# Key-value products per head into an open PSUM state, with the decay moved into the token tables

### What does this kernel compute?

```python
gamma = 1.0 - 2.0 ** (-5.0 - np.arange(H, dtype=np.float32))
scale = 1.0 / np.sqrt(D)
state = np.zeros((B, H, D, D), dtype=np.float32)
for t in range(S):
    state = gamma[None, :, None, None] * state + np.einsum('bhd,bhe->bhde', k[:, :, t], v[:, :, t])
    y[:, :, t] = scale * np.einsum('bhd,bhde->bhe', q[:, :, t], state)
x = np.ascontiguousarray(y.transpose(0, 2, 1, 3)).reshape(B * S, H * D)
x = _moe_ref(x=x, **moe_kwargs)            # max(h,0) + alpha*min(h,0)
return _moe2_ref(x=x, **moe2_kwargs)       # a rational function of h
```

### What was edited?

The state stays in PSUM, one bank per sequence, and every unit's key-value product is added to it there, one matmul of 64 by 64 per head (8 in a unit). Nothing is decayed between units: instead the tables for q and k are multiplied from chunk to chunk (q by the decay of a chunk, k by its inverse), six tables kept in one PSUM bank. ScalarE copies the state's own blocks to SBUF (two copies of 64 rows by 256 elements per unit) into tiles whose other blocks were zeroed once. TensorE's key-values of u+1 come directly behind the outputs of u, ahead of the scores of u+1. A 256 KB load of the decay mask is replaced by a row spread over the partitions.

```diff
--- before.py
+++ after.py
@@ -18,6 +18,7 @@
 
 
 
+import math
 from contextlib import ExitStack
 
 import concourse.bass as bass
@@ -74,7 +75,7 @@
             probs = ab("probs", [P, 2, H * P])
             state = ab("state", [P, 2, DM])
             token_decay = ab("token_decay", [P, 2 * H])
-            chunk_decay = ab("chunk_decay", [P, DM])
+            decay_step = ab("decay_step", [P, 2 * H])
             ident = ab("ident", [P, P])
             mask = ab("mask", [P, P])
         w_high = sb("w_high", [P, HIGH_BLOCKS, 2, 2 * HB], F32R)
@@ -96,7 +97,8 @@
         one_eps = sb("one_eps", [P, 1])
 
         banks = [ctx.enter_context(nc.psum_tensor(f"bank{i}", [P, 512], F32)) for i in range(8)]
-        qT_ps, kT_ps, s_even_ps, s_odd_ps, kv_ps, y_ps = banks[:6]
+        qT_ps, kT_ps, s_even_ps, s_odd_ps, kv_even_ps, y_ps, kv_odd_ps = banks[:7]
+        kv_ps = (kv_even_ps, kv_odd_ps)
         acc_ps = banks[:4]
         h_ps = banks[6:8]
         babs = banks[4]
@@ -105,9 +107,10 @@
 
 
 
-        table_ps = banks[7][:, 0:2 * H]
-        q_table = table_ps[:, 0:H].unsqueeze(2).to_broadcast([P, H, D])
-        k_table = table_ps[:, H:2 * H].unsqueeze(2).to_broadcast([P, H, D])
+        table_ps = banks[7]
+
+        def table(c, half):
+            return table_ps[:, bass.ds(c * 2 * H + half * H, H)].unsqueeze(2).to_broadcast([P, H, D])
 
         def token_half(half):
             return slice(half * TT // 2, (half + 1) * TT // 2)
@@ -128,14 +131,15 @@
         v_loaded = [sem(f"v_loaded{i}") for i in range(2)]
         w_loaded = [sem(f"w_loaded{i}") for i in range(4)]
         table_made = sem("table_made")
+        step_made = sem("step_made")
         scaled = sem("scaled")
         transposed = sem("transposed")
         qkT_ready = sem("qkT_ready")
         scores_done = sem("scores_done")
         probs_ready = sem("probs_ready")
         kv_done = sem("kv_done")
-        state_summed = sem("state_summed")
-        state_ready = sem("state_ready")
+        state_zeroed = sem("state_zeroed")
+        state_copied = sem("state_copied")
         inter_done = sem("inter_done")
         y_done = sem("y_done")
         x_hi_ready = sem("x_hi_ready")
@@ -195,7 +199,8 @@
             load_qk(0, 1)
 
             sp.wait_ge(decay_loaded, 16)
-            sp.dma_start(chunk_decay[:, :], decay[:, 2 * H:2 * H + DM]).then_inc(decay_loaded, 16)
+            sp.dma_start(decay_step[:, :], decay[P - 1:P, 0:2 * H].to_broadcast([P, 2 * H])
+                         ).then_inc(decay_loaded, 16)
             for r in range(2):
                 load_in(w1_in, r, 2 * r)
                 load_out(w1_out, r, 2 * r)
@@ -261,13 +266,34 @@
                                      y_ps[:, :].rearrange("p (k t) -> p k t", k=KC),
                                      ACT.Copy).then_inc(x_hi_ready, 1)
 
+            def copy_state(u, r):
+
+                act.wait_ge(kv_done, u + 1)
+                if isinstance(u, int) and u < 2:
+                    act.wait_ge(state_zeroed, 1)
+                else:
+                    act.wait_ge(inter_done, u - 1)
+                for j in range(2):
+                    rows = slice(j * D, (j + 1) * D)
+                    last = nc.scalar.activation(
+                        state[rows, r, :].rearrange("p (k e) -> p k e", e=P)[:, :, rows],
+                        kv_ps[r][rows, 0:PAIRS * D].rearrange("p (k e) -> p k e", e=D), ACT.Copy)
+                last.then_inc(state_copied, 1)
+
             evac_T(0, 0)
             evac_T(1, 1)
-            with act.Fori(0, CHUNKS - 2) as c:
+            for u in range(2):
+                copy_state(u, u)
+                y_hi(u, u, u * S)
+                evac_T(u + 2, u)
+            with act.Fori(1, CHUNKS - 2) as c:
                 for r in range(2):
+                    copy_state(2 * c + r, r)
                     y_hi(2 * c + r, r, r * S + c * P)
                     evac_T(2 * c + (r + 2), r)
             for u in range(UNITS - 4, UNITS):
+                if u + 2 < UNITS:
+                    copy_state(u, u % 2)
                 y_hi(u, u % 2, u % 2 * S + u // 2 * P)
                 if u + 2 < UNITS:
                     evac_T(u + 2, u % 2)
@@ -359,17 +385,16 @@
 
         @block.vector
         def _(dve):
-            for r in range(2):
-                nc.vector.memset(state[:, r, :], 0.0).then_inc(state_ready, 1)
+            nc.vector.memset(state[:, :, :], 0.0).then_inc(state_zeroed, 1)
 
             def scale(u, c, r):
 
-                for src, table, dst, loaded in ((raw_q, q_table, qs, q_loaded),
-                                                (raw_k, k_table, ks, k_loaded)):
+                for half, (src, dst, loaded) in enumerate(((raw_q, qs, q_loaded),
+                                                           (raw_k, ks, k_loaded))):
                     dve.wait_ge(loaded[r], 16 * c + 16)
                     nc.vector.tensor_tensor(
                         dst[:, r, :].rearrange("p (h d) -> p h d", d=D),
-                        src[:, r, :].rearrange("p (h d) -> p h d", d=D), table, ALU.mult
+                        src[:, r, :].rearrange("p (h d) -> p h d", d=D), table(c, half), ALU.mult
                     ).then_inc(scaled, 1)
 
             def mask_scores(u, r):
@@ -381,14 +406,12 @@
                         mask[:, :].unsqueeze(1).to_broadcast([P, PAIRS, P]), ALU.mult
                     ).then_inc(probs_ready, 1)
 
-            def update_state(u, r):
-                dve.wait_ge(inter_done, u + 1)
-                dve.wait_ge(kv_done, u + 1)
-                nc.vector.tensor_tensor(kv_ps[:, :], kv_ps[:, :], state[:, r, :], ALU.add
-                                        ).then_inc(state_summed, 1)
-                dve.wait_ge(state_summed, u + 1)
-                nc.vector.tensor_tensor(state[:, r, :], kv_ps[:, :], chunk_decay[:, :], ALU.mult
-                                        ).then_inc(state_ready, 1)
+            def next_table(c):
+
+                dve.wait_ge(table_made, c + 1)
+                nc.vector.tensor_tensor(table_ps[:, bass.ds(c * 2 * H + 2 * H, 2 * H)],
+                                        table_ps[:, bass.ds(c * 2 * H, 2 * H)], decay_step[:, :],
+                                        ALU.mult).then_inc(table_made, 1)
 
             def y_lo(u, col):
                 dve.wait_ge(x_hi_ready, u + 1)
@@ -404,23 +427,27 @@
 
             nc.vector.memset(one_eps[:, :], 1.0 + 1e-6).then_inc(one_made, 1)
             dve.wait_ge(decay_loaded, 16)
-            nc.vector.tensor_copy(table_ps, token_decay[:, :]).then_inc(table_made, 1)
+            nc.vector.tensor_copy(table_ps[:, 0:2 * H], token_decay[:, :]).then_inc(table_made, 1)
             dve.wait_ge(table_made, 1)
             scale(0, 0, 0)
             scale(1, 0, 1)
+
+            dve.wait_ge(decay_loaded, 32)
+            nc.vector.tensor_scalar(decay_step[:, 0:H], decay_step[:, 0:H], math.sqrt(D), None,
+                                    ALU.mult).then_inc(step_made, 1)
+            dve.wait_ge(step_made, 1)
+            for c in range(CHUNKS - 1):
+                next_table(c)
             dve.wait_ge(consts_made, 5)
             mask_scores(0, 0)
+            dve.wait_ge(table_made, CHUNKS)
             scale_again(2, 1, 0)
-            dve.wait_ge(decay_loaded, 32)
             with dve.Fori(0, CHUNKS - 2) as c:
                 for r in range(2):
-                    update_state(2 * c + r, r)
                     y_lo(2 * c + r, r * S + c * P)
                     mask_scores(2 * c + (r + 1), 1 - r)
                     scale_again(2 * c + (r + 3), c + (r + 3) // 2, 1 - r)
             for u in range(UNITS - 4, UNITS):
-                if u + 2 < UNITS:
-                    update_state(u, u % 2)
                 y_lo(u, u % 2 * S + u // 2 * P)
                 if u + 1 < UNITS:
                     mask_scores(u + 1, (u + 1) % 2)
@@ -640,18 +667,24 @@
                             last.then_inc(scores_done, 1)
 
             def key_values(u, r, c):
+
+                first = isinstance(u, int) and u < 2
+                if not first:
+                    pe.wait_ge(state_copied, u - 1)
                 pe.wait_ge(v_loaded[r], 16 * c + 16)
                 for p in range(PAIRS):
-                    cols = slice(p * P, (p + 1) * P)
-                    last = nc.tensor.matmul(kv_ps[:, cols], ks[:, r, cols], vt[:, r, cols],
-                                            start=True, stop=True)
+                    for j in range(2):
+                        head = slice(p * P + j * D, p * P + (j + 1) * D)
+                        last = nc.tensor.matmul(
+                            kv_ps[r][j * D:(j + 1) * D, p * D:(p + 1) * D], ks[:, r, head],
+                            vt[:, r, head], start=first and p == 0, stop=True, skip_group_check=True)
                 last.then_inc(kv_done, 1)
 
             def outputs(u, r, c):
 
                 first = isinstance(u, int) and u < 2
                 if not first:
```

(13 more changed lines are left out.)

### What did one profiled run look like?

The page is one execution under the profiler, slowest core; times in us unless marked ns, Lnnn a source line. Parts: engine busy times, 40 slices in busy tenths (PEclk is TensorE's granted clock), DMA queues, the critical chain, the costliest instruction groups (busy, mean ns, idle before and its releaser), DMA issues.

```text
span 596.3 us, 8805 instructions
## 1 busy us (share of the span) xinstructions
PE 583.6 (98%) x2944; PEld 486.2 (82%) x2944; DVE 393.6 (66%) x387; ACT 243.7 (41%) x399; POOL 328.1 (55%) x281
## 2 busy tenths in 40 slices
PE   5899999999999999999999999999999999999997
PEld 4799888888888888888888888888888888888885
DVE  3889554343454433353333899988898889898985
ACT  1333211110121011111112767767766766776664
POOL 2400499991000000068888679986777676767673
PEclk9999999999999999999999999999999999999999
DMA  9967433331000000013333100000100000100001
GB/s 201 188 157 161 121 110 101 110 108 37 1 0 0 0 0 0 0 52 90 105 88 106 35 18 2 1 0 2 71 0 0 0 0 0 70 1 1 1 1 70
DMA packets 63335, 29.94 MB, mean 50 GB/s; under 512 B 41168, under 2 KB 57552, under 8 KB 63312
## 3 DMA queue, kind: packets, MB, share of 16 engines
q1 hardware_dynamic: 60960, 29.64, 19.1%
q10 hardware_dynamic: 2352, 0.01, 0.2%
HBM read 26.50 MB, written 3.15 MB: 50 GB/s over the span
## 4 chain that ended last, share of the span: by engine, by line
PE 94%; DMA 2%; DVE 2%; issue 1%; SPq 1%; ACT 0%; POOL 0%; DVEq 0%; POOLq 0%
PE bank L746 42%; PE bank L684 15%; PE bank L688 15%; PE bank L687 15%; PE bank L665 2%; PE bank L657 1%; PE bank L646 1%; PE bank L637 1%; PE bank L626 1%; DMA raw_k<-in_k 1%; DMA raw_q<-in_q 1%; SPq L177 0%; DVE bank L512 0%; DVE x_lo L395 0%; DVE qs L370 0%
## 5 line engine op out<-in xcount | busy, mean ns | idle before, releaser
L484 DVE RECIPROCAL bank<-bank 128x512 f32<-128x512 f32 x47 | 158.2, 3366 | 1.6
L562 POOL TENSOR_TENSOR w_low<-staged,zero 128x512 f32 x40 | 41.7, 1042 | 181.0 <-PE bank L746 125.4
L285 ACT ACTIVATE g_hi<-bank 128x512 fp32r<-128x512 f32 x48 | 28.8, 599 | 218.7 <-PE bank L746 215.6
L684 PE MATMUL bank<-x_hi,w_low 128*128 (+1 forms) x240 | 93.7, 390 | 0.3 <-DVE x_lo L395 0.3
L688 PE MATMUL bank<-x_hi,w_low 128*128 (+1 forms) x240 | 93.4, 389 | 0.0
L687 PE MATMUL bank<-x_lo,w_low 128*128 (+1 forms) x240 | 93.4, 389 | 0.0
L433 DVE TENSOR_TENSOR g_lo<-bank,g_hi 128x512 fp32r<-128x512 f32 x48 | 33.2, 692 | 89.3 <-ACT g_hi L285 89.3
L597 POOL TENSOR_TENSOR g_lo<-g,g_hi 128x512 fp32r<-128x512 f32 x47 | 60.7, 1292 | 35.4 <-ACT g_hi L285 35.4
L746 PE MATMUL bank<-g_hi,w_low 128*128 128x512 f32 x240 | 78.8, 389 | 0.0
L585 POOL TENSOR_TENSOR upper<-upper,hsq 128x512 f32<-128x512 f32 x48 | 62.2, 1295 | 29.5 <-ACT upper L317 29.2
L441 DVE TENSOR_SCALAR upper<-bank,alpha_sb 128x512 f32<-128x512 f32 x48 | 36.0, 750 | 57.9 <-PE bank L688 57.9
(11 more groups left out here) (72 smaller groups left out, 1028.6 us busy)
## 6 DMA issues: line engine op xcount, KB each, us to landing
staged<-in_moe_w_in SPq DMA_DIRECT2D x32, 256.0 KB, 2.7
staged<-in_moe_w_out SPq DMA_DIRECT2D x32, 256.0 KB, 2.6
raw_q<-in_q SPq DMA_DIRECT2D x12, 256.0 KB, 4.5
raw_k<-in_k SPq DMA_DIRECT2D x12, 256.0 KB, 4.5
vt<-in_v SPq DMA_DIRECT2D x12, 256.0 KB, 3.1
out<-staged SPq DMA_DIRECT2D x12, 256.0 KB, 2.1
chunk_decay<-in_decay SPq DMA_DIRECT2D x1, 256.0 KB, 4.7
alpha_sb<-in_moe_alpha ACTq DMA_DIRECT2D x1, 8.0 KB, 4.6
```

Of the source, the lines that this page charges most:

```text
L484: nc.vector.reciprocal(den[:, :], den[:, :]).then_inc(dve_t, 1)
L562: pool.tensor_tensor(hi, src, zero[:, :].unsqueeze(1).to_broadcast([P, 1, HB]), ALU.add).then_inc(w_hi_made, 1)
L684: mm = nc.tensor.matmul(ps, hi, xh, start=kc == 0, stop=False)
```

### What were the times without the change?

| | |
|---|---|
| median of 3 runs | 597.75 us (597.58 to 599.23) |
| profiled execution, span | 596.3 us |
| TensorE (PE) busy | 583.6 us, 98% |
| VectorE (DVE) busy | 393.6 us, 66% |
| ScalarE (ACT) busy | 243.7 us, 41% |
| GpSimd (POOL) busy | 328.1 us, 55% |
| granted TensorE clock, every slice | full (9 in tenths, 1.00 in the stretches looked at) |

### What did the forecast say?

The prediction took TensorE to bound the attention stage, with VectorE running beside it. From 597.75 us it took off 2.1 for the steady part and 0.6 for the startup, giving 595.0 us, range 592.8 to 597.4.

### Did it help?

The kernel now needs 0.51% less time.

The changed kernel takes 595.07 us (median of 4 runs, 593.64 to 596.44) against 597.82 us for the kernel before: a ratio of 0.9949, 95% interval 0.9934 to 0.9964. It is faster by 0.5%, 2.75 us in the medians.

The account below looks back on a forecast made before the run.

Parts of the forecast that it names:

- the steady part: Attention units after the startup: 0.3 us saved per unit by the shorter key-value block, over 7 units, 2.1 us gained.
- the startup: Before the steady part: the wait for VectorE's state update goes, but scores now wait for the values; net gain about 0.6 us.
- TensorE sets the pace: Attention stage: TensorE goes from block to block without a wait, 4.97 us per unit, and bounds the time.
- VectorE's two state operations do not bind: Attention unit: removing operations of 0.70 and 0.69 us relieves VectorE, about 4.8 us per unit, which runs beside TensorE.
- The size of the key-value block: TensorE's key-value block per unit: 0.99 us falls to 0.70, between 0.45 and 0.88 from weight loads; 0.3 us saved.
- The place in the order: Startup: the second unit's key-values stand ahead of its scores, which now wait for the values; no separate steady-part gain named.
- the 1.41 us wait for the state update: Startup: the second unit's key-values waited 1.41 us for VectorE and began at 19.10; that wait goes.
- The landing: Startup: the second unit's values, issued at 11.81 us, land at 18.2, or perhaps 17.5 with one 256 KB load less.

### Why was the prediction right, and where it was right by chance?

The prediction was 595.0 us and the kernel took 595.07, but both terms of its sum were off, and the errors cancelled. A unit is the attention's work on one chunk of 128 tokens of one sequence. For the steady part, 7 units, the prediction had a gain of 2.1 us; the profiles give 3.4. For the startup ahead of it the prediction had a gain of 0.6 us; of the 2.75 us measured between the medians, the steady part leaves a loss of about 0.6. That a time 0.1 us from the measured one came out of these two terms was luck; that TensorE sets the pace and that the shorter products pay was not.

**The main cause is the narrow key-value block on TensorE, which sets the pace of the attention's steady part.** With the products narrowed to 64 columns per head, and nothing else changed, a unit fell from 4.97 to 4.65 us; in the changed kernel, where they also stand behind the outputs, it is 4.49 us. Over 7 intervals that is 3.4 us. With the products made wide again inside the changed kernel, a unit took 5.12 us and the kernel 600.19 us, slower than the kernel before at 597.98. Block by block, the 0.48 us are 0.43 in the key-value block itself (0.99 to 0.56) and 0.09 in the output block ahead of it (1.02 to 0.93), less about 0.06 in the first transposes, which now stand behind a block of another shape.

**That VectorE's two state operations do not bind: right in the steady part.** With them kept and the narrow products behind the scores, a unit is 4.65 us; with them gone and TensorE in the same order, it is 4.65 us as well. A later guess, that VectorE would become the pace as soon as TensorE's unit got shorter (about 4.83 us), fell: its operations, nearly back to back in the trace, overlap at their ends, and they fit a unit of 4.65 us. Whether they would fit 4.49 us was not tried, and there is little room: VectorE was idle for only 0.23 us of the 4.65. At the start they may count: with narrow products behind the scores in both kernels, the one without the state operations takes 593.60 to 594.06 us at a mean clock of 1.000, the one with them 595.47. But these two differ in the loads and tables of the startup as well, so the share of the state operations is not shown.

**The size of the key-value block: mis-sized.** The prediction took 0.70 us for the block, between bounds of 0.45 and 0.88 us from the weight loads, and so 0.3 us per unit. Measured are 0.56 us and 0.48 us per unit. The loads alone do not give the length: those of the outputs and those of the narrow products have the same shape and last the same (median 137 and 138 ns), but the 16 of the outputs, with 128 columns moved behind each, stretch over 0.85 us, and those of the products, with 64 columns, over 0.60. So the length went with the columns moved. It did not halve with them (0.93 to 0.56 us), and what sets the rest was not taken apart.

**The place in the order: its effect on the steady part was not seen at all.** Width and place act together:

| unit, us | products behind the scores | products behind the outputs |
|---|---|---|
| wide (128 by 128) | 4.97 | 5.12 |
| narrow (128 by 64 tiles) | 4.65 | 4.49 |

The tile shape is the part of TensorE's array that an instruction uses, rows by columns. The outputs use tiles of 128 by 64, the scores 64 by 128, the transposes and the state product 128 by 128. Narrow products behind the outputs have the outputs' shape, and a unit changes shape 3 times; behind the scores they make it 4. Wide products have the shape of the transposes, so it is the other way round. The two narrow kernels with the products behind the scores, one with VectorE's state update and one with the open PSUM state, both have 4.65 us, so how the state is kept does not move the unit, and the wide pair, which differs in that too, can be compared. So the fourth change of shape costs 0.16 us in the narrow row and 0.15 in the wide one, and at an equal number of changes the narrow block saves 0.48 us (4.97 to 4.49, three changes) or 0.47 (5.12 to 4.65, four). Narrowing alone, behind the scores, gave only 0.32 because it brought the fourth change with it. The time sits beside the change: the same output block takes 0.93 us before a block of its own shape and 1.02 before another, the wide product block 1.00 and 1.09, and the first transposes take 0.44 us behind a block of their own shape and 0.49 to 0.50 behind another. The Trainium skill, page "TensorEngine Tiling (Array Packing)", section "Key Properties", says that changing the tiling mode, not just the tile, drains TensorE. The trace agrees, at 0.15 and 0.16 us per change; that these are the drain and nothing else was not taken apart further.

**The startup: the wait was seen, the clock was not.** The prediction had a net gain of 0.6 us, from the 1.41 us wait for the state update that goes, less what the later values cost. The landing was forecast well (17.5 us; the products began at 17.80). But the scores of that unit, whose inputs were ready at 14.9 us, stood behind these products, TensorE idled for 2.53 us, and in this wait its clock fell to half, for 6.8 us. In the profiled execution the first state product came 1.64 us later than before, not 0.6 us earlier.

Without the fall the startup gains. In an execution of the same kernel with a mean clock of 1.000 the span was 591.9 us, 4.4 below the kernel before's 596.3, 1.0 more than the steady part's 3.4. An estimate from the kernel with wide products, whose clock stayed up, gives the same: from its second unit's products to the first state product it took 25.71 - 17.91 = 7.80 us; less 2 x 0.63 us for two narrow units (5.12 - 4.49) and begun at 17.80, that is 24.3 us, 1.0 ahead of the kernel before's 25.29.

With the scores put first again TensorE idled 2.02 us, the clock stayed at 1.00, the first state product began 3.43 us earlier than in the profiled execution of the changed kernel, and the kernel took 593.92 us although its unit is 0.16 us longer. With the second unit's values loaded ahead of the weights the kernel took 594.37 us, a smaller gain than expected: the next q and k landed about 1 us later and were now what TensorE waited for, and the clock was again at half, for 3.4 us.

The spread goes with the clock too: the same changed kernel took 593.64 us in the execution with a mean granted clock of 1.000 and 596.44 in the one with 0.994. At 1.000 the three kernels cannot be told apart: 593.64 us for the changed one, 593.60 to 594.06 with the scores first, 593.92 with the values loaded early. The 1.15 us between the medians of the first two are therefore the clock's, as far as these few executions show it, and the order can have a part in them only by keeping the clock up, which is not shown; their intervals against the kernel before (0.9934 to 0.9964 and 0.9913 to 0.9942) just overlap.

### What carries over to other kernels?

Where TensorE issues without a wait, order its blocks so that neighbours have the same tile shape: here narrow products moved next to blocks of their own tile shape won 0.16 us per unit beyond their own shortening, and wide ones moved away from theirs lost 0.15. Before a block is moved ahead of another on an in-order engine, look at what each waits for in the startup, not only in the steady part: a block ready at once that stands behind a late transfer gives away time, and can give away the clock as well. And a forecast that comes out right is to be checked term by term: here 1.3 us too little in the steady part and 1.2 us too much in the startup hid behind a time that was right to 0.1 us. Where a few executions differ in the mean granted clock, compare those with the same one before an edit is given the credit: here that took away the difference between three kernels.

### What did the runs show of the hardware that was not expected?

- A change between tile shapes on TensorE cost 0.15 and 0.16 us, in two pairs of kernels, one with narrow and one with wide products, in which the same move in the order takes away a change or adds one.
- An fp32 block of 16 instructions in 128 by 64 tiles took 0.93 us with 128 moving columns each and 0.56 us with 64, with weight loads of the same shape and duration.
- Idle time of TensorE in the startup and the clock behind it, one profiled execution each: 1.41 us and 1.00; 2.02 us and 1.00; 2.72 us and 1.00; 2.53 us and half clock for 6.8 us, from 0.5 us before the end of the wait; 3.38 us and half clock for 3.4 us, from 0.5 us after its end; waits of 1.07, 0.36 and 1.19 us and half clock for 3.4 us. The order is not by the length of the longest gap, and what decides it is not shown here. The cost was large beside a 0.5% effect: 593.64 us in the execution at a mean of 1.000 and 596.44 us in that at 0.994.
- The clock's row in the view is no account of the first 12 to 15 us: the first scores block took 2.08 us in all six profiles, with 1.00 shown, and takes 1.16 us later.
